# One fold for two heads, with the high and low rows of the attention sums added by VectorE

## The diff under test

Only in the second head of a pair is the order of the high and low halves of V swapped. ScalarE copies the rows of `o_ps` that hold the low sums (64 partitions) to `low_out`, and VectorE adds the high rows of `o_ps` to them into its half of the partitions of `ot`. `ot` now holds two heads and has two buffers, and a fold multiplies both heads at once with a `comb` of 144 columns: 16 folds in place of 32, each still three float32 products. The folds have PSUM bank 5 to themselves in their step, the reciprocals and the divisions are done once for two heads, and the copies of the row sums too. Folds move from the steps with n % 3 = 2 to steps 3 and 6 of the next pair, and the feature products from steps with n % 3 = 0 alone to steps 0, 2, 8 and 9 of a pair. In steps with n % 3 = 2 the value products, which wait for `ot`, come behind the step's feature products. The routing's small products move out of the loop over units. The logits of a pair are added one after the other.

```diff
@@ -66,6 +66,7 @@
 PARTS = 7
 WARM = (10, 1, 1, 4, 4)
 COMB = HD + E
+BOTH = 2 * COMB
 SCALE = HD ** -0.5
 MISS = 2.0 ** 30
 FEATS = 3 * BITS
...
@@ -209,18 +210,22 @@
         v_split = a("v_split", [P, 2, QT, P], F32R)
         w_bits, w_bits2 = a("w_bits", [P, 2, P], F32R), a("w_bits2", [P, 2, P], F32R)
         w_part, w_both = a("w_part", [P, 2, 2, P], F32R), a("w_both", [P, 2, P], F32R)
-        comb = a("comb", [P, HEADS, COMB])
+        comb = a("comb", [P, KD, BOTH])
         proj_raw = a("proj_raw", [P, 2, P])
         probs = a("probs", [P, 3, SEQ])
         pt_hi = a("pt_hi", [P, 2, QT, HALF], F32R)
         pt_lo = a("pt_lo", [P, 2, QT, HALF], F32R)
-        ot = a("ot", [P, HALF])
+        low_out = a("low_out", [P, HALF])
         raffine = a("raffine", [P, 12, 2])
-        rsum, rden, rinv = a("rsum", [P, 2, QT]), a("rden", [P, 2, HT]), a("rinv", [P, HT])
-        x_out = a("x_out", [P, 2, QT, 2 * COMB])
+        rsum, rden, rinv = a("rsum", [P, 2, QT]), a("rden", [P, 2, HT, 2]), a("rinv", [P, HT * 2])
+        x_out = a("x_out", [P, 2, QT, BOTH])
         m01 = a("m01", [P, 2, TT])
         mid_f = a("mid_f", [P, TT])
         bias2 = a("bias2", [P, 2, TT, E])
+        att.close()
+        att = ExitStack()
+        a("under_ot", [P, 16 * SEQ + 2 * QT * (HD + P) + 4 * P])
+        ot = a("ot", [P, 2, HALF])
         att.close()
         att = ExitStack()
         a("under_pairs", [P, 2 * KD * F + 2 * FC * D + KD * F + FC * D + 2 * FC * BLOCK + 2 * BT * D])
...
@@ -364,12 +370,12 @@
 
 
 
-        UNIT = [("fq", 0), ("k", 0), "fold", ("fq", 1), ("k", 1), "fold",
-                ("fk", 0), ("q", 0), "fold", ("fk", 1), ("q", 1), "fold"]
+        UNIT = [[("fq", 0)], [("k", 0)], [("fq", 1)], [("fold", 0)], [("k", 1)], [],
+                [("fold", 1)], [("q", 0)], [("fk", 0)], [("fk", 1)], [("q", 1)], []]
         AHEAD = {"q": 2, "k": 1, "fq": 1, "fk": 1}
         EARLY_UNITS = [[], [], [("fk", 0, 0), ("fk", 1, 0)], [("fq", 0, 0), ("fq", 1, 0)], [("fq", 0, 1)], [("fq", 1, 1)],
-                       [("fk", 0, 1)], [("fk", 1, 1)], [("fold", 0, None)], [("q", 0, 2)], [("q", 1, 2)],
-                       [("fold", 1, None)]]
+                       [("fk", 0, 1)], [("fk", 1, 1)], [], [("q", 0, 2)], [("q", 1, 2)], []]
+        LAST_FOLDS = {STEPS + 2: 2 * PAIRS - 2, STEPS + QT - 1: 2 * PAIRS - 1}
         first_bank = lambda kind, hf: bank[:, (4 if kind[-1] == "k" else 6) + hf, 0:HALF]
 
         def units_at(n):
...
@@ -378,13 +384,17 @@
                 return EARLY_UNITS[n]
             if n in (ROW_STEP, ROW_STEP + 1):
                 return [("rows", n - ROW_STEP, None)]
+            if n in LAST_FOLDS:
+                return [("fold", LAST_FOLDS[n], None)]
             j, s = divmod(n, 2 * QT)
-            if UNIT[s] == "fold":
-                half = (n - 8) // 3
-                return [("fold", half, None)] if half < 2 * BH else []
-            kind, hf = UNIT[s]
-            pair = j + AHEAD[kind]
-            return [(kind, hf, pair)] if pair < PAIRS else []
+            found = []
+            for kind, hf in UNIT[s]:
+                if kind == "fold":
+                    if j < PAIRS:
+                        found.append((kind, 2 * (j - 1) + hf, None))
+                elif j + AHEAD[kind] < PAIRS:
+                    found.append((kind, hf, j + AHEAD[kind]))
+            return found
 
         TOP, BOT = slice(0, HD), slice(HD, P)
 
...
@@ -656,9 +666,10 @@
                 if h >= 2:
                     pool.wait_ge(av_done, QT * (h - 1))
                 pool.wait_ge(v_in[h % 2], 16 * (h // 2 + 1))
-                pool.tensor_copy(v_split[:, h % 2, :, 0:HD], v_raw[:, h % 2]).then_inc(v_hi_done, 1)
+                hi, lo = (TOP, BOT) if h % 2 == 0 else (BOT, TOP)
+                pool.tensor_copy(v_split[:, h % 2, :, hi], v_raw[:, h % 2]).then_inc(v_hi_done, 1)
                 pool.wait_ge(v_hi_done, h + 1)
-                pool.tensor_tensor(v_split[:, h % 2, :, HD:P], v_raw[:, h % 2], v_split[:, h % 2, :, 0:HD],
+                pool.tensor_tensor(v_split[:, h % 2, :, lo], v_raw[:, h % 2], v_split[:, h % 2, :, hi],
                                    ALU.subtract).then_inc(v_split_done, 1)
 
             def k_lows(hf, pair):
...
@@ -940,15 +951,16 @@
                 pe.wait_ge(split, split_no(hf, pair))
                 pe.matmul(p_ps, w_bits[:, side], lo[:, cols], start=False, stop=True).then_inc(feat_made, 1)
 
-            def fold(half, p_ps):
-
-
-                pe.wait_ge(ot_ready, half + 1)
-                if half == 0:
+            def fold(no, p_ps):
+
+
+                pair, hf = divmod(no, 2)
+                pe.wait_ge(ot_ready, 4 * pair + 3 + hf)
+                if no == 0:
                     pe.wait_ge(gate_in, 64)
                 for t in range(HT):
-                    mm = pe.matmul(p_ps[:, t * COMB:t * COMB + COMB], ot[:, t * P:t * P + P],
-                                   comb[:, half // 2 % HEADS, :], start=True, stop=True)
+                    mm = pe.matmul(p_ps[:, t * BOTH:t * BOTH + BOTH], ot[:, hf, t * P:t * P + P],
+                                   comb[:, pair % KD, :], start=True, stop=True)
                 mm.then_inc(comb_made, 1)
 
             def wait_unit(unit):
...
@@ -1092,10 +1104,33 @@
                     turn_probs(n - 2)
                 if n == STEPS + 2:
                     first_up(0, (2, 3))
-                if 0 <= n - 5 < STEPS:
+                unit_first = n % 3 == 2 and 2 * QT <= n < STEPS
+                if 0 <= n - 5 < STEPS and not unit_first:
                     values(n - 5)
                 if n == STEPS + QT - 1:
                     first_up(1, (0, 1))
...
                 for unit in units_at(n):
...
@@ -1104,35 +1139,15 @@
...
-                    make_unit(unit, lane[0])
+                    make_unit(unit, bank[:, 5] if unit[0] == "fold" else lane[0])
+                if unit_first:
+                    values(n - 5)
 
 
             def route_counts():
 
                 pe.wait_ge(extra_made, 4)
-                pe.wait_ge(norm_done, 2 * BH)
+                pe.wait_ge(norm_done, BH)
                 pe.matmul(cnt_ps, ones_b[:], part0_b[:], start=True, stop=False)
                 pe.matmul(cnt_ps, ident_b[:], pad_b[:], start=False, stop=False)
                 pe.wait_ge(hot_ready, 1)
...
@@ -1475,18 +1490,20 @@
 
             def row_sums(half):
 
+                pair, hf = half // 4, half % 2
                 act.wait_ge(exp_done, 3 * half + 3)
-                if half >= 2:
-                    act.wait_ge(norm_step, half - 1)
-                act.activation(rden[:, half % 2], rsum[:, (half // 2) % 2, half % 2 * HT:half % 2 * HT + HT], ACT.Copy,
+                if pair:
+                    act.wait_ge(norm_step, 2 * pair + hf - 1)
+                act.activation(rden[:, hf].rearrange("p t d -> p d t"), rsum[:, :, hf * HT:hf * HT + HT], ACT.Copy,
                                bias=1e-9).then_inc(rden_made, 1)
 
             def outputs(half):
 
+                to, of = (TOP, BOT) if half // 2 % 2 == 0 else (BOT, TOP)
                 act.wait_ge(av_done, 3 * half + 3)
                 if half:
-                    act.wait_ge(comb_made, half)
-                act.activation(ot[:], o_ps, ACT.Copy).then_inc(ot_ready, 1)
+                    act.wait_ge(ot_ready, half)
+                act.activation(low_out[to], o_ps[of], ACT.Copy).then_inc(low_ready, 1)
 
             def first_w2(fc):
 
...
@@ -1511,7 +1528,7 @@
                     outputs((n - 8) // 3)
                 if 0 <= n - 1 < STEPS:
                     exps(n - 1)
-                if n % 3 == 0 and n >= 6:
+                if n % 3 == 0 and n >= 6 and (n // 3 - 2) % 4 >= 2:
                     row_sums(n // 3 - 2)
                 if 0 <= n - 2 < STEPS:
                     turned(n - 2, 0)
...
@@ -1752,23 +1769,32 @@
                 dve.tensor_tensor(pt_lo[part], lane[1 + hf].rearrange("p (k c) -> p k c", k=HT), pt_hi[part],
                                   ALU.subtract).then_inc(pt_ready, 1)
 
-            def inverses(half):
-                dve.wait_ge(rden_made, half + 1)
-                if half:
-                    dve.wait_ge(norm_done, half)
-                dve.reciprocal(rinv[:], rden[:, half % 2]).then_inc(norm_step, 1)
-
-            def normalise(half, p_ps):
+            def outputs(half):
 
                 pair, par, hf = half // 4, half // 2 % 2, half % 2
-                dve.wait_ge(norm_step, half + 1)
-                dve.wait_ge(comb_made, half + 1)
-                if half % 4 == 0 and pair >= 2:
+                rows = (TOP, BOT)[par]
+                dve.wait_ge(low_ready, half + 1)
+                if pair:
+                    dve.wait_ge(comb_made, 2 * pair - 1 + hf)
+                dve.tensor_tensor(ot[rows, hf], o_ps[rows], low_out[rows], ALU.add).then_inc(ot_ready, 1)
+
+            def inverses(no):
+                dve.wait_ge(rden_made, no + 1)
+                if no:
```

(106 more changed lines are left out.)

## What the kernel has to compute

```python
# attention: q, k, v are (2, 8, 768, 64), proj is (64, 6), all float32
q_bits = (np.einsum('bhsd,dk->bhsk', q, proj) > 0); k_bits = ...
mask = q_bucket[:, :, :, None] == k_bucket[:, :, None, :]
scores = np.where(mask, scale * np.matmul(q, k.transpose(0, 1, 3, 2)), -1e9)
attn = np.exp(scores - max); attn = attn / (sum + 1e-9)
x = np.matmul(attn, v)                  # then (2 * 768, 8 * 64) = (1536, 512)
# mixture of experts: 1536 tokens, 8 experts, D = 512, F = 1024
logits = x @ w_gate + modality_bias[modality_id]; e_idx = np.argmax(logits, axis=1)
out[mask] = gate_w[mask, None] * (np.maximum(x[mask] @ w1[e], 0.0) @ w2[e])
# and a dense layer, d_ff = 2048
h = x @ w_in; out = (np.maximum(h, 0.0) + alpha * np.minimum(h, 0.0)) @ w_out
```

## Baseline

| | |
|---|---|
| time, median of 3 runs | 683.05 us (682.06 to 685.83) |
| the profiled execution's own time, its span | 683.42 us, 681.6 us |
| busy over the span: PE, DVE, ACT, POOL | 99%, 67%, 51%, 39% |
| granted TensorE clock over the span | 0.999 |
| folds (L950), first and last start | 30.9 us, 258.2 us; 192 passes |
| in 20 to 60 us: DVE, ACT, POOL busy | 35.91, 31.88, 32.79 of 40 us |

### Profiler output for the unedited kernel

How to read it: one execution, slowest core, us unless ns; L and a number is a source line. 1 busy time by engine, 2 the same in 40 slices (tenths; PEclk the granted TensorE clock), 3 DMA queues, 4 the chain that set the end, 5 groups by cost and what they waited for, 6 DMA issues and landing times.

```text
span 681.6 us, 12018 instructions
## 1 busy us (share of the span) xinstructions
PE 672.3 (99%) x3917; PEld 598.3 (88%) x3918; DVE 458.1 (67%) x967; ACT 348.2 (51%) x698; POOL 263.3 (39%) x359
## 2 busy tenths in 40 slices
PE   8999999999999999999999999999999999999998
PEld 5899999999899999989988988888888888888886
DVE  7988888889998889414411226666676666766664
ACT  7688888888787892224411234333443333433332
POOL 6799787877789971312015201400026000000000
PEclk9999999999999999999999999999999999999999
DMA  6777685765545601891013028100012000010001
GB/s 208 193 208 203 174 257 145 237 169 170 130 117 145 218 23 28 307 335 34 31 62 107 18 66 266 40 0 0 0 47 77 0 0 0 10 54 0 0 1 62
DMA packets 43986, 70.56 MB, mean 104 GB/s; under 512 B 4268, under 2 KB 21420, under 8 KB 43940
## 3 DMA queue, kind: packets, MB, share of 16 engines
q1 hardware_dynamic: 38932, 57.40, 28.2%
q0 software_dynamic: 2560, 8.39, 4.1%
q10 hardware_dynamic: 2448, 4.20, 1.6%
HBM read 34.60 MB, written 17.30 MB: 76 GB/s over the span
## 4 chain that ended last, share of the span: by engine, by line
PE 88%; DVE 3%; POOL 2%; SPq 2%; DMA 2%; ACT 2%; issue 1%; ACTq 0%; DVEq 0%; POOLq 0%
PE bank L1047 7%; PE bank L1345 6%; PE bank L1347 6%; PE bank L1346 6%; PE bank L1357 6%; PE bank L1359 6%; PE bank L1358 6%; PE bank L1066 4%; PE bank L1068 4%; PE bank L1030 4%; PE bank L1031 4%; PE bank L1286 3%; PE bank L1290 3%; PE bank L1288 3%; PE bank L1184 3%; PE bank L1183 3%
## 5 line engine op out<-in xcount | busy, mean ns | idle before, releaser
L1456 ACT ACTIVATE probs<-bank,raffine 128x768 f32<-128x768 f32 x96 | 95.3, 992 | 34.1 <-DVE raffine L1744 33.8
L1736 DVE TENSOR_REDUCE bank<-bank 128x1 f32<-128x768 f32 x96 | 92.4, 962 | 10.2 <-PE bank L1031 8.5
L1047 PE MATMUL bank<-cst,probs 128*128 128x128 f32 x576 | 80.9, 274 | 1.4 <-DVE pt_lo L1752 1.0
L1605 ACT ACTIVATE wi_hi<-ff_raw 128x512 fp32r (+1 forms) x48 | 30.3, 632 | 91.5 <-PE bank L1347 91.4
L1047 PEld LDWEIGHTS bank<-cst,probs 128*128 128x128 f32 x576 | 67.3, 140 | 9.5 <-issue 3.2
L1752 DVE TENSOR_TENSOR pt_lo<-bank,pt_hi 128x384 fp32r<-128x384 f32 x128 | 70.2, 549 | 7.4 <-ACT pt_hi L1473 6.2
L1345 PE MATMUL bank<-x_hi,wi_hi 128*128 128x512 f32 (+1 forms) x192 | 74.4, 387 | 0.0
L2036 DVE SCALAR_TENSOR_TENSOR ht_lo<-bank,ht_hi 128x512 fp32r<-128x512 f32 x28 | 19.0, 689 | 81.7 <-ACT ht_hi L1547 81.7
L1346 PE MATMUL bank<-x_lo,wi_hi 128*128 128x512 f32 (+1 forms) x192 | 73.9, 385 | 0.0
L1347 PE MATMUL bank<-x_hi,wi_lo 128*128 128x512 f32 (+1 forms) x192 | 73.8, 385 | 0.0
L1066 PE MATMUL bank<-pt_hi,v_split 128*128 128x384 f32 x192 | 72.8, 379 | 0.0
(11 more groups left out here) (339 smaller groups left out, 1652.1 us busy)
## 6 DMA issues: line engine op xcount, KB each, us to landing
stacks<-nat SPq DMA_DIRECT2D x84, 192.0 KB, 3.9
y_slots<-zeros SPq DMA_DIRECT2D x14, 512.0 KB, 3.8
w_raw<-in_moe_w SPq DMA_DIRECT2D x6, 1024.0 KB, 10.1
ff_raw<-in_moe_w_in SPq DMA_DIRECT2D x8, 512.0 KB, 7.2
ff_raw<-in_moe_w_out SPq DMA_DIRECT2D x4, 1024.0 KB, 10.1
y_slots<-y_sb ACTq DMA_DIRECT2D x14, 256.0 KB, 2.0
v_raw<-in_v SPq DMA_DIRECT2D x16, 192.0 KB, 4.4
x_rows<-x_out SPq DMA_DIRECT2D x8, 384.0 KB, 3.3
```

The costliest lines, as they stand in the source:

```text
L1047: mm = pe.transpose(lane[1 + hf][:, t * P:t * P + P], probs[:, m % 3, kt * P:kt * P + P], C["ident"])
L1456: act.activation(probs[:, m % 3, :].rearrange("p (a c) -> p a c", a=2), s_ps[m % 2], ACT.Exp, bias=raffine[:, col, 1:2], scale=raffine[:, ...
L1736: dve.tensor_reduce(rmin_ps[n % 2], s_ps[n % 2], AX.XY, ALU.min).then_inc(rmin_done, 1)
```

## A guess before measuring

TensorE was taken to bound the attention: 8.9 us freed by the folds, less about 2 us for the later release of the sums and some 1.5 us of VectorE waits, leaves 5.5 us, so 677.5 us, range 672.5 to 684 us.

## Timing with the edit

The edit cost 1.3% of the run time.

| | before | changed |
|---|---|---|
| time, median | 684.09 us (681.84 to 685.83, 6 runs) | 692.92 us (691.20 to 694.25, 6 runs) |
| ratio to before | | 1.0133, 95% interval 1.0111 to 1.0154 |
| profiled execution's own time, its span | 683.42 us, 681.6 us | 692.91 us, 690.8 us |

A forecast was written before the change was run, and what follows sets the result against it.

The forecast's parts named there:

- The fold: TensorE: six passes of 144 columns take 0.74 us; 16 folds take 11.9 us against 20.8 us before, freeing 8.9 us.
- VectorE's load: VectorE: 32 additions, some 17 us, net 12 us more work; 88% to about 95% busy, costing some 1.5 us of waits.
- The release of the sums: Before the value products: VectorE's addition ends 0.2 us late; half of these steps lose a few tenths, about 2 us in all.
- The forecast's way to the other side: VectorE holds the sums 0.4 us at each of 32 halves: 12.8 us paid for 8.9 gained, 687 us; chance of slower 0.13.
- All of the 8.9 us on the path: TensorE in the attention: the whole 8.9 us freed by the folds lies on the path.

The follow-up runs named there:

- run 11: Not a label: 11 counts stretched additions. That run: changed kernel, value products wait for ScalarE's copy alone, additions read SBUF; 692.78 us, ratio 1.0155.

## Afterwards

### Why the prediction was wrong

- **The fold.** Forecast: six passes of 144 columns take 0.74 us, 16 folds in place of 32 free TensorE of 8.9 us. The size was right: the new fold took 0.73 to 0.74 us in the chain of work.
- **VectorE's load: the term that failed.** The forecast gave VectorE a net 12 us of work, saw it rise from 88% to about 95% busy, and priced this at 1.5 us of waits. The work was sized about rightly: an addition took 0.55 us, 17.6 us for all 32, and VectorE's busy time rose from 35.26 to 37.33 us of the same 40 us, which is 93%. The price was wrong. Without the addition, all else as changed, the ratio to the kernel before fell from 1.0133 to 0.9993 (681.99 us): the addition costs 9.6 us, its release of the sums included. And 32 additions into an unused buffer, put in the old kernel, cost 7.2 us (ratio 1.0106), though no instruction waits for them. **The main cause of the slowdown is the 32 additions on VectorE, above all by the time that they take in its queue.** How much of the 9.6 us is this time alone stays open. The additions put in the old kernel lasted longer, 22.4 us in all, and held up GpSimd too; at their price 17.6 us would cost 5.7 us (an estimate), and the rest would be the release, the fold's wait, or both.
- **Why a queue with idle time has no room.** VectorE does its work in order, and each step asks it for the minimum, the scale and bias, and one or two low halves, on which ScalarE's exponents and TensorE's transposes wait within the same or the next steps. Its idle tenth is mostly waits for those engines: of 22.0 us idle between 60 and 260 us of the old kernel, 6.5 us were for scores, 5.2 us for ScalarE's high halves and 4.7 us for feature products. With the additions ScalarE's wait for scale and bias grew: from 25.3 to 37.1 us in the old kernel, and it was 32.8 us in the changed kernel and 24.0 us in the changed kernel without them. The Trainium skill, "TensorE: Matmul & The Clock Gate", section "Architectural detail: the array is 16× 32×32, not 1× 128×128", says that VectorE's queue is strictly first in, first out; the trace agrees, since instructions without a reader delay those behind them.
- **The release of the sums.** The forecast gave 2 us to the longer release of the PSUM bank. The runs fit a size like this, but do not isolate it. With the value products waiting for ScalarE's copy alone, TensorE's 2.3 us of waits at them (60 to 260 us) were gone, and three of the four steps of a pair of heads that have an addition became 0.17 us shorter together, 1.4 us over 8 pairs by estimate. The whole did not get faster, 692.78 us against 692.92: the transposes waited 6.9 us for VectorE's low halves in place of 1.6, and in that run 11 of the 32 additions were stretched, 22.1 us in all in place of 17.6. The forecast's way to the other side, 687 us with a chance of 0.13, named VectorE's late minima too but put its 12.8 us on this release, 0.4 us at each of 32 halves; the side came true, at 692.92 us, and that mechanism was not the main one.
- **All of the 8.9 us on the path.** Not so. Even without the addition an undisturbed pair of heads took 28.82 us where its parts add up to 28.42. Of this 0.27 us stand in one step, in which the second three transposes waited 0.28 us for a low half of VectorE; that the shorter steps no longer cover VectorE and ScalarE is likely, but no run shows it. With no addition and the late transfer mended the kernel was faster by 0.37% (680.19 against 682.19 us), 2.5 us of the 8.9. About 0.4 us for each of 8 pairs is seen in that way; the other 3 us were not taken apart.
- **What was not looked at: SyncE's queue.** The forecast has no term for it, and one transfer order was tested. The last pair's key features were computed at 215.9 us but stood behind a load of weights, which itself waited for GpSimd, and left at 218.75 us; TensorE waited 3.1 us for them in place of 0.7. With these features sent ahead of the weights the changed kernel took 688.98 us, ratio 1.0099 in place of 1.0133, so this is 2.3 us by ratios. In the kernel without the addition the same edit gave 0.30%.
- **Routing operations in front of the addition.** Issuing the addition ahead of them gave 691.49 us, ratio 1.0131, which the noise does not tell from the change; by the starts of the steps it is worth 1 us at most.

### What to carry to other kernels

An engine that works in order and is asked for something in each step may have no free time to give, even if it shows as idle for a tenth of the span. Work moved to it needs a price before it is set against the saving elsewhere: here 9.6 us for 17.6 us of additions in the changed kernel, and 7.2 us for 22.4 us of them in the old one, from a third to somewhat over a half of their duration. To test such a price, put the bare instructions into the old kernel with nothing depending on them, and then look at how long they take there: here, with their operands read from elsewhere, they took longer than the instructions that they stood for. And when a wait names a buffer, free that buffer alone before believing it: here most of the wait moved to the next product that needed VectorE.

### What the runs showed of the hardware that was not expected

**How long an addition on VectorE takes beside GpSimd depends on its operands.** The changed kernel's addition of 64 x 384 float32 reads one operand from PSUM and one from SBUF; all 32 took 539 to 561 ns, also while GpSimd was at work (0.56 us at 203.38 us, beside a GpSimd operation from 203.32 to 204.33 us). The same size of addition with both operands in SBUF took up to 1.37 us: started at 203.84 us, with GpSimd's operation running from 203.78 to 204.78 us, it ended at 205.21 us, 0.43 us behind GpSimd's end. In the old kernel with 32 such additions one started at 190.01 us and ended 0.42 us behind a GpSimd operation that ended at 190.87 us. GpSimd is held up as well: its copy behind the addition of 203.84 us took 0.94 us, where it took 0.61 us in the changed kernel. In both of these runs an SBUF operand was also a single column broadcast to 384, and no run parts that from the missing PSUM operand. So a stand-in for an instruction should read its operands as the instruction does.

**A wait of TensorE can also bring its clock down.** TensorE waited 3.07 us for the key features in the changed kernel, until 222.75 us. Around the end of this wait its granted clock fell to 0.50, which is 1.2 GHz of 2.4, as the windows show (us, PE, PEld, DVE, ACT, POOL busy, PEclk):

```profile
222.00:223.00 1.00, 0.26 (x1) 0.29 (x2) 0.00 (x0) 0.00 (x0) 1.00 (x1) 0.80 0.02 6
223.00:224.00 1.00, 1.00 (x4) 1.00 (x5) 0.00 (x0) 0.00 (x0) 0.92 (x3) 0.50 0.00 0
224.00:225.00 1.00, 1.00 (x6) 0.90 (x5) 0.60 (x1) 0.00 (x0) 1.00 (x2) 0.50 0.45 164
225.00:226.00 1.00, 1.00 (x6) 1.00 (x5) 0.80 (x2) 0.81 (x2) 0.92 (x2) 0.50 0.26 98
226.00:227.00 1.00, 1.00 (x7) 1.00 (x7) 0.32 (x3) 0.82 (x2) 0.92 (x3) 0.99 0.00 0
```

Six transposes took 1.48 us there in place of 0.82 in the next step (record lengths, in the timeline). With the addition issued ahead, TensorE waited 3.19 us at the same place and its clock was 0.50 behind it too, and without the addition it waited 2.43 us, until 216.21 us, and had 0.54 between 218 and 220 us; with the release alone freed, it waited 2.10 us and kept 1.00 there. With the features sent first there was no such wait, and the clock stayed at 1.00. What the low clock cost is not shown: the step behind the wait took 2.95 us where a plain one takes 2.07, but the same step took 2.89 us at full clock with the features sent first, where a value product waited 0.61 us for GpSimd. The Trainium skill, "TensorE: Matmul & The Clock Gate", section "What's actually happening", says that an idle array is gated to 1.2 GHz and that activity lifts it again; the trace agrees, with one wait in the middle of an otherwise full stage.
